# Attention, routed experts and gated MLP on one core: scatters behind the next mask, one store moved, two down-projection parts prepared among the gate units

**Profile.** The page is one execution under the profiler, slowest core; times in us unless marked ns, Lnnn a source line. Parts: engine busy times, 40 slices in busy tenths (PEclk is TensorE's granted clock), DMA queues, the critical chain, the costliest instruction groups (busy, mean ns, idle before and its releaser), DMA issues.

```text
span 1319.6 us, 32435 instructions
## 1 busy us (share of the span) xinstructions
PE 1162.7 (88%) x13156; PEld 987.3 (75%) x13156; DVE 884.3 (67%) x1851; ACT 566.8 (43%) x1152; POOL 666.4 (51%) x455
## 2 busy tenths in 40 slices
PE   5778885899689997999799997999899998879998
PEld 3455554787579986888589986787789977659987
DVE  8999999977697689877387689776678430022210
ACT  5677764555443345545343345454542221111112
POOL 5977775877563348666463348564852130010013
PEclk9888877899799988999999988999999999999999
DMA  3654427699434352999334352998333388954411
GB/s 119 251 184 144 135 90 277 214 390 389 138 133 158 127 212 91 366 346 345 118 134 161 128 208 89 336 349 288 97 113 129 128 307 308 389 173 158 171 59 33
DMA packets 127199, 263.46 MB, mean 200 GB/s; under 512 B 8823, under 2 KB 25591, under 8 KB 126784
## 3 DMA queue, kind: packets, MB, share of 16 engines
q1 hardware_dynamic: 118240, 245.42, 51.9%
q0 software_dynamic: 3520, 11.52, 2.6%
q10 hardware_dynamic: 5280, 4.33, 1.1%
HBM read 233.33 MB, written 31.07 MB: 200 GB/s over the span
## 4 chain that ended last, share of the span: by engine, by line
PE 60%; issue 13%; DVE 8%; POOL 7%; DMA 7%; ACT 3%; SPq 0%; ACTq 0%; POOLq 0%; DVEq 0%
PE pC L1264 7%; PE pA L1252 7%; PE psTU L1189 4%; PE psTU L1173 3%; DVE wk L944 3%; DMA e<-in_w 3%; PE psS L1164 3%; POOL sc L583 2%; PE pC L1315 2%; PE pD L1315 2%; DVE m L935 2%; PE pD L1316 2%; PE pC L1316 2%; PE pC L1317 2%; PE pD L1317 2%
## 5 line engine op out<-in xcount | busy, mean ns | idle before, releaser
L583 POOL TENSOR_SCALAR sc<-sc,m 128x576 f32<-128x576 f32 x144 | 248.9, 1729 | 238.2 <-DVE m L935 155.3
L935 DVE MAX8 m<-wk 128x8 f32<-128x576 f32 x432 | 310.2, 745 | 0.1
L944 DVE MATCH_REPLACE8 wk<-m,wk 128x576 f32<-128x576 f32 x288 | 213.8, 742 | 0.0
L585 POOL TENSOR_TENSOR ex<-sc,ex 128x576 f32<-128x576 f32 x144 | 204.4, 1419 | 12.0
L1173 PE MATMUL psTU<-cs,ex 128*128 128x128 f32 x720 | 114.5, 293 | 64.9 <-POOL ex L585 62.6
L1173 PEld LDWEIGHTS psTU<-cs,ex 128*128 128x128 f32 x720 | 91.7, 151 | 96.3 <-POOL ex L585 84.4
L935 DVE MAX8 m<-sc 128x8 f32<-128x576 f32 x144 | 108.5, 754 | 78.7 <-ACT sc L666 78.0
L615 POOL TENSOR_TENSOR al<-a,ah 128x512 fp32r<-128x512 f32 x48 | 62.5, 1305 | 189.6 <-ACT ah L790 189.6
L677 ACT ACTIVATE pT<-psTU 128x640 f32<-128x640 f32 x144 | 101.5, 705 | 118.3 <-PE psTU L1173 115.5
L666 ACT ACTIVATE sc<-psS 128x576 f32<-128x576 f32 x144 | 93.8, 651 | 127.3 <-POOL ex L585 91.7
L1189 PEld LDWEIGHTS psTU<-vb,pT 128*64 128x64 f32 x2560 | 93.8, 146 | 55.3 <-ACT pT L677 31.1
(11 more groups left out here) (167 smaller groups left out, 2553.4 us busy)
## 6 DMA issues: line engine op xcount, KB each, us to landing
e<-in_w SPq DMA_DIRECT2D x120, 1024.0 KB, 8.8
wh<-wh_scratch SPq DMA_DIRECT2D x48, 512.0 KB, 3.6
wl<-wl_scratch SPq DMA_DIRECT2D x48, 512.0 KB, 4.5
more<-in_w SPq DMA_DIRECT2D x12, 1024.0 KB, 15.0
rq<-in_qx SPq DMA_DIRECT2D x32, 320.0 KB, 4.1
rk<-in_kx SPq DMA_DIRECT2D x32, 288.0 KB, 4.1
wh_scratch<-wh SPq DMA_DIRECT2D x12, 512.0 KB, 2.7
wl_scratch<-wl SPq DMA_DIRECT2D x12, 512.0 KB, 4.2
```

The source lines that it names most:

```text
L583: nc.gpsimd.tensor_scalar(sc[n % SB][:, :], sc[n % SB][:, :], m8[n % SB][:, TOPK - 1:TOPK], None, ALU.is_ge).then_inc(mask_ready, 1)
L585: nc.gpsimd.tensor_tensor(ex[n % 2][:, 0:S], sc[n % SB][:, :], ex[n % 2][:, 0:S], ALU.mult).then_inc(probs_ready, 1)
L935: nc.vector.max(m8[n % SB][:, 8 * r:8 * r + 8], (wk[n % 2] if r else sc[n % SB])[:, :]).then_inc(done, 1)
L944: nc.vector.match_replace(out=wk[n % 2][:, :], in_to_replace=m8[n % SB][:, 8 * r:8 * r + 8], in_values=(wk[n % 2] if r else sc[n % SB])[:, ...
```

**Old kernel.**

| what | before |
| --- | --- |
| time, median of 3 runs | 1317.67 us |
| profiled execution: its own time / its span | 1321.41 / 1319.6 us |
| TensorE matmul busy | 1162.7 us, 88% of the span |
| VectorE busy | 884.3 us, 67% |
| GpSimd busy | 666.4 us, 51% |
| ScalarE busy | 566.8 us, 43% |
| mean granted TensorE clock | 0.944 |
| chain that ended last | TensorE 60%, issue 13%, VectorE 8%, GpSimd 7%, DMA 7%, ScalarE 3% |
| GpSimd's wait ahead of the masks (L583), for thresholds | 155.3 us |

**Task.**

```python
scores = scale * np.matmul(q, k.transpose(0, 1, 3, 2))
kth = np.partition(scores, -top_k, axis=-1)[..., -top_k:-top_k + 1]   # top_k = 32
scores = np.where(scores >= kth, scores, -1e9)
attn = softmax(scores); x = attn @ v                       # 2304 x 512

do_compute = x @ w_skip > 0
e_idx = argmax(x @ w_gate); gate_w = its softmax value       # 8 experts
y = gate_w * (relu(x @ w1[e_idx]) @ w2[e_idx])             # 512 -> 1024 -> 512
x = x + y                                                  # where do_compute

g = x @ w_gate2                                            # 512 -> 1536
out = (g * sigmoid(g) * (x @ w_val)) @ w_out               # 1536 -> 512
```

**Change tried.** On GpSimd, the five scatters of an image leave windows 3 and 4 (two and three) for windows 4 and 5 (three and two). On ScalarE, the store of expert 7 is issued right after its copy, not later in the next window. In the last image, the rounding of the first two parts of the down projection is issued after gate units 21 and 23, and waits only for the units whose columns it reads; TensorE no longer waits for all units there. Two parts of the down projection before it (7 and 8) stand ahead of the late experts.

```diff
--- before.py
+++ after.py
@@ -621,10 +621,10 @@
                 if m:
                     for k in splits_at(m - 1, w - 1):
                         alo(m - 1, k)
-                if w == W_PLACE:
-                    scatter(m, range(0, 2))
                 if w == W_PLACE + 1:
-                    scatter(m, range(2, NT))
+                    scatter(m, range(0, 3))
+                if w == W_PLACE + 2:
+                    scatter(m, range(3, NT))
                 if w == W_LATE + 1:
                     gather(m, range(0, 3))
                 if w == W_LATE + 2:
@@ -783,8 +783,8 @@
             def ahi(m, k):
                 n, t, s = part0(m) + k, k // THIRDS, k % THIRDS
                 col = column0(m) + t * P
-                if k == 0:
-                    act.wait_ge(a_ready, UNITS * (m + 1))
+                if t == 0:
+                    act.wait_ge(a_ready, UNITS * m + 2 * PF * (s + 1))
                 wait(act, o_ready, n - 1)
                 wait(act, a_lo, n - 1)
                 nc.scalar.activation(ah[n % 2][:, :, :], a32[:, s * PF:(s + 1) * PF, col:col + P], ACT.Copy).then_inc(a_hi, 1)
@@ -809,7 +809,7 @@
                     router_exp(m)
                 if w == W_TURN:
                     copy_tokens(m, 0)
-                if W_EXP < w <= W_LATE and (w - 1 - W_EXP) % 2:
+                if W_EXP < w < W_LATE and (w - 1 - W_EXP) % 2:
                     j = (w - 1 - W_EXP) // 2
                     store_y(m, j, j % 2)
                 if m:
@@ -835,7 +835,9 @@
                     j, second = (w - W_EXP) // 2, (w - W_EXP) % 2
                     if second:
                         keep_y(m, j, j // 2, j % 2)
-                        if j % 2 and j + 1 < NE:
+                        if j + 1 == NE:
+                            store_y(m, j, j % 2)
+                        elif j % 2:
                             copy_tokens(m, j // 2 + 1)
                     else:
                         relu(m, j)
@@ -876,8 +878,8 @@
                 keep_out(m - 1, 3, TAIL_O)
                 for u in range(UNITS):
                     tanh_unit(m, u)
-                ahi(m, 0)
-                ahi(m, 1)
+                    if u >= UNITS - 4 and u % 2:
+                        ahi(m, (u - UNITS + 4) // 2)
                 for k in range(THIRDS * down_tiles(m)):
                     if k + 2 < THIRDS * down_tiles(m):
                         ahi(m, k + 2)
@@ -1322,8 +1324,6 @@
                 if 0 in fs:
                     if s == 0:
                         wait(pe, o_copied, tile0(m) + t + 1 - len(banks))
-                    if k == 0:
-                        pe.wait_ge(a_ready, UNITS * (m + 1))
                     pe.wait_ge(a_lo, n + 1)
                 for f in fs:
                     fc, o, hi, lo = s * PF + f, banks[t % len(banks)][:, :], ah[n % 2][:, f, :], al[n % 2][:, f, :]
@@ -1408,8 +1408,9 @@
                     tail_expert(m, j, second)
                     if not second and j % 2 and j + 1 < NE:
                         turn_tokens(m, j // 2 + 1)
+                tail_down(m - 1, 7, 8)
                 late_experts(m)
-                tail_down(m - 1, 7, 8, 9)
+                tail_down(m - 1, 9)
                 for t in range(3):
                     turn_x(m, t)
                 tail_down(m - 1, 10)
```

**After the run.** New time over old: 0.9967, so close to no change.

| what | before | after |
| --- | --- | --- |
| time, median of 12 runs | 1316.89 us (1313.15 to 1320.21) | 1312.49 us (1307.97 to 1318.08) |
| after / before | | 0.9967, 95% interval 0.9952 to 0.9982 |
| profiled execution: its own time / its span | 1321.41 / 1319.6 us | 1318.08 / 1316.3 us |
| mean granted TensorE clock | 0.944 | 0.941 |

The kernel is 4.4 us faster, a third of a per cent. The profiled execution after is the slowest of its twelve, and it was already 1.4 us behind when the ranks of the first image were copied (220.65 against 219.20 us), before the moved scatters, the earliest part to act. So I compare stretches of a few microseconds, not the two spans.

A forecast was written before the change was run, and what follows sets the result against it. The prediction saw scatters held by TensorE's wait for tokens, and gains at the third image's store and in the last image: 1317.7 - 2.7 - 1.0 - 0.5 = 1313.5, said as 1314.0 us, range 1308.5 to 1319.0.

The forecast's parts named there:

- the early rounding: Last image, between last gate unit and last down projection: rounding and residual, 2.7 us bare with hand-overs, go completely.
- the two down parts moved: Last image, after the last expert, where TensorE issues nothing for 2.58 us: two down parts start earlier, gain about 1 us.
- the earlier store: Third image only, end of the experts: store leaves 3 us earlier, gather also waits behind residual copy; gain about 0.5 us.
- the moved scatters: All three images: masks some 4.8 us earlier, TensorE waits for tokens instead; credited nothing, from 2 us won to 1.5 lost each.
- its way to a slower kernel: Each image: TensorE waits 5 us for tokens, returns at half clock, experts start 2 to 3 us later; 1321 us, chance 0.08.

**Why the forecast time was nearly right, and three of its terms were not.**

The forecast was 1314.0 us, 3.7 us under before: its terms were 2.7 us for the early rounding, 1.0 for the two down parts moved, 0.5 for the earlier store and nothing for the moved scatters, which makes 1313.5, said as 1314.0. Measured were 1312.49 us, 4.4 us under before. Each part alone, or added to another, measured: early rounding 3.8 us won, store 2.9 us won, two down parts 0.7 us won, scatters 3.9 us lost, together 3.5 us won. The whole change with only the scatters put back took 1307.99 us, 8.7 us under before.

**The main cause of the gain: in the last image TensorE no longer waits, bare, ahead of the last down projection, and no longer runs at half clock behind that wait.** The forecast had the wait, 2.7 us, and stopped there. From the last product of the gate units to the last copy the kernel before needs 45.40 us; every kernel with the early rounding needs 40.75 us. With the wait left in place and 18 unused matmuls put into it, the stretch was 43.81 us: 1.6 us of the 4.65 are matmuls that ran at a granted clock of 0.57 over 4 us because TensorE had stood idle 2.78 us. The levels are 1.2 and 2.4 GHz; the trace of before shows it in matmuls every 0.43 us, then every 0.23 us. The Trainium skill (TensorE: Matmul & The Clock Gate, What's actually happening) says that "the default state is throttled, and activity releases the throttle"; by that rule, matmuls put into the wait should keep the pace without removing the wait, and the trace agrees. The term was mis-sized: 2.7 us said, 4.65 us in the traces (up to 5.9 against another kernel without the early rounding), 3.8 us in the time of that part alone.

**The store: a false premise.** The forecast said that only the third image's fixed experts end the experts and the first two images store a late expert afterwards (one for the tokens that found no place among their expert's 64). Only the second does. In the first image nothing stands between the store of expert 7 and the gather; the distance from the expert's copy to the gather fell from 7.85 to 4.96 us, and the store moved alone took the time from 1316.67 to 1313.78 us. In the third image the forecast held: the gather also waits behind a residual copy, and the distance fell by 0.2 us only. The number of late experts depends on the data and could have been read from the trace: the transposes of late tokens stand in it at one time.

**The scatters: right order of events, wrong price.** The forecast had the masks 4.8 us earlier (4.7 measured in the second image), the last scatter ending near 515.3 us (515.6) and the tokens turned at 519.5 to 521 us (519.93), with TensorE standing still meanwhile. It priced that at nothing and kept the half clock for its way to a slower kernel, which had a chance of 0.08. But the half clock was the likely case. TensorE's waits for masks and tokens around the scatters are 7.5 us long in sum in the second image, before and after: one wait of 6.08 us for a mask became waits of 1.20 and 2.72 us for masks and 3.60 us for the tokens. (In the third image the sum is 7.5 us before and 8.9 us after.) The earlier mask was used, then, but the time it saved was waited away again, and where one stretch at half clock had followed the one long wait, two followed now. What ran at half clock cost some 1.2 us more than before in the second image and 1.9 us in the third (estimates from busy time and granted clock in half microseconds). With only the scatters moved the kernel took 1321.12 us against 1317.22, 3.9 us more, of which 3.7 us are found between the copy of the ranks and the second token transpose of the three images.

**The two down parts: not shown.** The forecast had 1 us. Added to the early rounding they made 0.7 us, which these runs cannot tell from nothing. The idle time of TensorE behind the last expert, 2.58 us before, is gone in all three traces with the new order, but up to the first gate unit the traces of the two orders overlap.

So the total fitted by luck: an undersized gain, an overlooked gain and an overlooked loss cancelled to within 1.5 us. By intervals, the early rounding and the 8.7 us of the change without its scatters are clear of zero. The loss by the scatters and the gain by the store each just touch zero as times of their own; they rest on their stretches of the traces beside the measured 1307.99 us.

**What to carry to other kernels.**

A wait of TensorE can cost more than its length: look at the granted clock in the microseconds behind it, and add what the same matmuls take longer. Here the waits of 2.78 us ahead of the last down projection and of 6.08, 2.72 and 3.60 us around the scatters were each followed by a stretch at half clock, while behind a wait of 1.20 us it stayed at 1.00. So a long wait that is broken into several can cost more than before, even if their sum stays the same. When work is moved past a transfer, price the transfer's round trip at its new place; an engine that is relieved gains nothing for the kernel if the next one now waits for memory. Where a branch depends on the data, count in the trace how often it was taken, image by image, before calling a step hidden behind it.

**What the runs showed of the hardware that was not expected.**

In the third image of the kernel with only the scatters moved the granted clock was 0.50 already in the 5 us ahead of the token transpose, behind a wait of 3.6 us for a mask. So the two waits ran into one slow stretch, from 809 to 823 us.

The same wait of 2.78 us ahead of the last down projection was followed by 3.6 us at half pace in the kernel before and by 5.7 us in the kernel with only the scatters moved.

Single executions of one kernel differ by up to 14 us (1308.87 to 1323.12 us over 35 runs of the kernel before), which is three times the whole effect: a difference of two spans says nothing here, while the last down projection had 40.75 us in all four traces with the early rounding.
